# A new order of work at the switch from attention to experts, weight differences on GpSimd, and banks opened without zeros

### What does this kernel compute?

```python
scores = scale * np.matmul(q, k.transpose(0, 1, 3, 2))       # (4, 8, 576, 576)
scores = np.where(block_i >= block_j, scores, -1e9)          # blocks of 64
attn = softmax(scores)
x = (attn @ v).transpose(0, 2, 1, 3).reshape(2304, 512)
p = domain_probs / (domain_probs.sum(-1, keepdims=True) + 1e-9)
for e in range(4):
    h = np.maximum(x @ w1[e], 0.0)                           # 512 -> 1024
    out += p[:, e:e + 1] * (h @ w2[e])                       # 1024 -> 512
```

### What was edited?

In the ninth turn of the loop the four first differences of `w2` go from VectorE (`w2_sums(0)`) to GpSimd; the low parts of the sums (`sums_lo_of(0)`), made before the three `h_lo` parts so far, are made after them; the splits of w1 and w2, `h_sums` and the casts on ScalarE take other places. `down(0, ...)` takes its products in the order 1, 2, 3, 7, 6, 4, 5 and waits for `sums_ready` only ahead of product 7. In all of the four blocks, the first matmul into a bank wrote 512 columns, the second half of them from a block of zeros; now it writes its own 256 columns with `start`, and the first matmul of the other half adds to what `start` has opened.

```diff
-        B12, B11, B22, B21, T1, T2, T3, T4, ZERO = range(9)
+        B12, B11, B22, B21, T1, T2, T3, T4 = range(8)
...
+        FIRST_PRODUCTS = ((1, A11, B11), (2, A12, B21), (3, S4, B22), (7, S3, T3), (6, S2, T2), (4, A22, T4), (5, S1, T1))
...
 GpSimd
-            nc.gpsimd.memset(w2_hi[0][:, ZERO, :].bitcast(F32), 0.0).then_inc(zeros_ready, 1)
...
+            def first_w2_sums():
+                raw = w2_raw[0]
+                pool.wait_ge(w2_loaded[0], 16)
+                nc.gpsimd.tensor_tensor(raw[:, T1, :], raw[:, B12, :], raw[:, B11, :], ALU.subtract).then_inc(w2_summed, 1)
...
                 if t > 0:
                     scale_tail(t - 1)
+                if t > 2:
+                    x_lo_of(t - 3)
                 if t == PAIRS:
                     widen_inverse(t - 1)
-                if t > 2:
-                    x_lo_of(t - 3)
+                    first_w2_sums()
...
 ScalarE
                 if now:
                     exp(t, 0)
+                if not now:
+                    x_hi_of(t - 3)
                 if before:
                     transposed_hi(t - 1, 3, 0)
+                if not now:
+                    w1_hi_of(1)
...
                 else:
                     w2_hi_of(0)
-                    w1_hi_of(1)
+                    h_hi_of(0, 0)
                 if before:
                     move_output(1, t - 1, 0)
...
                 else:
-                    h_hi_of(0, 0)
+                    sums_hi_of(0)
                 if before:
                     move_output(2, t - 1, 1)
...
-            sums_hi_of(0)
             h_hi_of(0, 1)
+            h_hi_of(0, 2)
             x_hi_of(PAIRS - 2)
             x_hi_of(PAIRS - 1)
...
 VectorE
                 if not now:
+                    h_sums(0, 0)
                     transposed_lo(t - 1, 4, 0)
                     transposed_lo(t - 1, 4, 1)
...
                 else:
-                    h_sums(0, 0)
-                    w2_sums(0)
+                    w1_lo_of(1)
+                    w2_lo_of(0)
                 if before:
                     add_output(1, t - 1, 0)
...
-            w1_lo_of(1)
             hidden(0, 1)
+            h_sums(0, 1)
             add_output(2, PAIRS - 1, 1)
             scale_output(PAIRS - 1)
-            h_sums(0, 1)
-            w2_lo_of(0)
-            sums_lo_of(0)
             for part in range(3):
                 h_lo_of(0, part)
+            sums_lo_of(0)
...
 TensorE, down(s, first, end)
-                    if s < STAGES:
+                    if 0 < s < STAGES:
                         pe.wait_ge(sums_ready, s + 1)
...
-                for n, (p, a, w) in enumerate(PRODUCTS[first:end]):
+                for p, a, w in (PRODUCTS if s > 0 else FIRST_PRODUCTS)[first:end]:
+                    if s == 0 and p == 7:
+                        pe.wait_ge(sums_ready, 1)
...
                         for m, (x, y) in enumerate(((h_lo, w2_hi), (h_hi, w2_lo), (h_hi, w2_hi))):
-                            words, moving = slice(t * HD, (t + 1) * HD), y[r][:, w, :]
-                            begins = i == 0 and t == 0 and m == 0
-                            if begins and rows > 1:
-
-                                words, moving = slice(0, rows * HD), y[r][:, w:ZERO + 1:ZERO - w, :]
-                            last = nc.tensor.matmul(banks[:, P_BANK[p], words], x[r][:, a, tokens], moving, start=begins,
+
+                            last = nc.tensor.matmul(banks[:, P_BANK[p], words], x[r][:, a, tokens], y[r][:, w, :],
+                                                    start=i == 0 and t == 0 and m == 0,
                                                     stop=i == STAGES - 1 and t == rows - 1 and m == 2)
```

More of the change, by code:

```diff
@@ L103, in place_w2 @@
         def place_w2(r, top):
-            w2_hi[r], top = place(f"w2_hi{r}", [P, 9, HD], F32R, top)
+            w2_hi[r], top = place(f"w2_hi{r}", [P, 8, HD], F32R, top)
             w2_raw[r], _ = place(f"w2_raw{r}", [P, 8, HD], F32, top)
@@ L220, in block_attention_moe @@
         sums_kept = sem("sums_kept")
-        zeros_ready = sem("zeros_ready")
         w2_summed = sem("w2_summed")
@@ L507, in split_first_w1 @@
                                         ALU.subtract).then_inc(w1_ready, 1)
+            def first_w2_sums():
+                raw = w2_raw[0]
+                pool.wait_ge(w2_loaded[0], 16)
+                nc.gpsimd.tensor_tensor(raw[:, T1, :], raw[:, B12, :], raw[:, B11, :], ALU.subtract).then_inc(w2_summed, 1)
+                nc.gpsimd.tensor_tensor(raw[:, T3, :], raw[:, B22, :], raw[:, B12, :], ALU.subtract).then_inc(w2_summed, 1)
+                pool.wait_ge(w2_summed, 1)
+                nc.gpsimd.tensor_tensor(raw[:, T2, :], raw[:, B22, :], raw[:, T1, :], ALU.subtract).then_inc(w2_summed, 1)
+                pool.wait_ge(w2_summed, 3)
+                nc.gpsimd.tensor_tensor(raw[:, T4, :], raw[:, T2, :], raw[:, B21, :], ALU.subtract).then_inc(w2_summed, 1)
             sum_gates()
@@ L571, in sums_hi_of @@
                 act.wait_ge(w2_summed, 4 * (s + 1))
-                nc.scalar.copy(w2_hi[r][:, T1:ZERO, :], w2_raw[r][:, T1:, :]).then_inc(sums_hi_done, 1)
+                nc.scalar.copy(w2_hi[r][:, T1:, :], w2_raw[r][:, T1:, :]).then_inc(sums_hi_done, 1)
             def h_hi_of(s, part):
@@ L624, in _ @@
                     transposed_hi(t - 1, 3, 1)
-                if t > 2:
+                if t > 2 and now:
                     x_hi_of(t - 3)
@@ L677, in _ @@
                     h_hi_of(s, 1)
-                if not plain(s):
+                if s > 0 and not plain(s):
                     h_hi_of(s, 2)
@@ L767, in sums_lo_of @@
                 dve.wait_ge(sums_hi_done, s + 1)
-                nc.vector.tensor_tensor(w2_lo[r][:, T1:, :], w2_raw[r][:, T1:, :], w2_hi[r][:, T1:ZERO, :].bitcast(F32),
+                nc.vector.tensor_tensor(w2_lo[r][:, T1:, :], w2_raw[r][:, T1:, :], w2_hi[r][:, T1:, :].bitcast(F32),
                                         ALU.subtract).then_inc(sums_ready, 1)
@@ L1149, in down @@
                     pe.wait_ge(w2_ready, s + 1)
-                    if s < STAGES:
+                    if 0 < s < STAGES:
                         pe.wait_ge(sums_ready, s + 1)
-                    else:
+                    elif s > 0:
                         pe.wait_ge(sums_loaded[r], 32 * ((s - STAGES) // 2 + 1))
@@ L1158, in down @@
                         pe.wait_ge(x_scaled, PAIRS)
-                        pe.wait_ge(zeros_ready, 1)
-                for n, (p, a, w) in enumerate(PRODUCTS[first:end]):
+                for p, a, w in (PRODUCTS if s > 0 else FIRST_PRODUCTS)[first:end]:
+                    if s == 0 and p == 7:
+                        pe.wait_ge(sums_ready, 1)
                     pe.wait_ge(h_ready, 2 * s + sums(s) + (1 if a < A12 else 2 if a < S1 else 3))
@@ L1170, in down @@
                         tokens = slice(t * P, (t + 1) * P)
+                        words = slice(t * HD, (t + 1) * HD)
                         for m, (x, y) in enumerate(((h_lo, w2_hi), (h_hi, w2_lo), (h_hi, w2_hi))):
-                            words, moving = slice(t * HD, (t + 1) * HD), y[r][:, w, :]
-                            begins = i == 0 and t == 0 and m == 0
-                            if begins and rows > 1:
-                                words, moving = slice(0, rows * HD), y[r][:, w:ZERO + 1:ZERO - w, :]
-                            last = nc.tensor.matmul(banks[:, P_BANK[p], words], x[r][:, a, tokens], moving, start=begins,
+                            last = nc.tensor.matmul(banks[:, P_BANK[p], words], x[r][:, a, tokens], y[r][:, w, :],
+                                                    start=i == 0 and t == 0 and m == 0,
                                                     stop=i == STAGES - 1 and t == rows - 1 and m == 2)
```

### What did one profiled run look like?

One profiled execution on the slowest core, in us unless ns is written; L12 is line 12 of the kernel. 1 busy time (PEld: TensorE's weight loads), 2 busy tenths in 40 slices (PEclk: granted clock), 3 DMA queues, 4 the chain that ended last, 5 costly groups with the idle time before them and its releaser, 6 DMA issues.

```text
span 977.9 us, 16466 instructions
## 1 busy us (share of the span) xinstructions
PE 958.0 (98%) x6342; PEld 853.5 (87%) x6342; DVE 754.7 (77%) x1268; ACT 504.9 (52%) x938; POOL 163.6 (17%) x207
## 2 busy tenths in 40 slices
PE   8999999989999999999999999999999999999998
PEld 6888888879999899999999898998989989998787
DVE  6999999899999998676666866766777667676664
ACT  6999999854454554333333434434434434434443
POOL 8788888700000000000000000000000000000000
PEclk9999999999999999999999999999999999999999
DMA  3343334038566567876666677656667756656553
GB/s 105 86 136 87 84 86 144 14 119 265 177 198 221 185 199 249 253 224 207 202 193 203 215 235 231 211 180 208 218 195 217 239 190 195 210 170 200 179 170 127
DMA packets 71006, 176.79 MB, mean 181 GB/s; under 512 B 27024, under 2 KB 27536, under 8 KB 70928
## 3 DMA queue, kind: packets, MB, share of 16 engines
q1 hardware_dynamic: 70928, 175.73, 57.6%
HBM read 154.18 MB, written 21.53 MB: 180 GB/s over the span
## 4 chain that ended last, share of the span: by engine, by line
PE 80%; ACT 8%; DVE 6%; issue 4%; DMA 2%; POOL 0%; ACTq 0%; DVEq 0%; POOLq 0%
PE banks L1038 39%; PE banks L1177 33%; ACT probs L542 3%; PE banks L1139 3%; DMA w_raw<-w 2%; ACT x_moved L553 2%; DVE pT_lo L708 2%; PE banks L998 2%; ACT pT_hi L548 2%; PE banks L1019 1%; DVE neg_max L688 1%; DVE x_sum L726 1%; PE banks L979 1%; DVE x_sum L718 1%; DVE w_lo L749 1%
## 5 line engine op out<-in xcount | busy, mean ns | idle before, releaser
L589 ACT CAST h_hi<-h_sum 128x512 fp32r<-128x512 f32 (+2 forms) x224 | 145.9, 652 | 330.7 <-DVE h_sum L792 199.6
L1177 PE MATMUL banks<-w_hi,h_lo 128*128 128x256 f32 (+1 forms) x896 | 256.1, 286 | 2.0 <-DVE h_lo L823 2.0
L1177 PE MATMUL banks<-w_hi,h_hi 128*128 128x256 f32 x896 | 253.5, 283 | 0.0
L1177 PE MATMUL banks<-w_lo,h_hi 128*128 128x256 f32 x896 | 253.4, 283 | 0.0
L1038 PE MATMUL banks<-x_lo,w_hi 128*128 128x512 f32 (+1 forms) x640 | 238.0, 372 | 0.6 <-DVE h_sum L792 0.5
L1038 PE MATMUL banks<-x_hi,w_lo 128*128 128x512 f32 (+1 forms) x640 | 236.9, 370 | 0.0
L1038 PE MATMUL banks<-x_hi,w_hi 128*128 128x512 f32 (+1 forms) x640 | 235.4, 368 | 0.0
L792 DVE SCALAR_TENSOR_TENSOR h_sum<-banks,gate 128x512 f32<-128x512 f32 (+1 forms) x160 | 101.8, 636 | 127.1 <-PE banks L1038 126.6
L1177 PEld LDWEIGHTS banks<-w_hi,h_lo 128*128 128x128 f32 x896 | 171.3, 191 | 7.3 <-issue 2.3
L1177 PEld LDWEIGHTS banks<-w_lo,h_hi 128*128 128x128 f32 x896 | 171.4, 191 | 4.8
L1177 PEld LDWEIGHTS banks<-w_hi,h_hi 128*128 128x128 f32 x896 | 171.3, 191 | 1.2
(11 more groups left out here) (93 smaller groups left out, 1164.9 us busy)
## 6 DMA issues: line engine op xcount, KB each, us to landing
w_raw<-w SPq DMA_DIRECT2D x160, 512.0 KB, 3.8
w_hi<-sums_d SPq DMA_DIRECT2D x48, 512.0 KB, 5.8
w_lo<-sums_d SPq DMA_DIRECT2D x48, 512.0 KB, 6.6
qk_raw<-qk SPq DMA_DIRECT2D x15, 608.0 KB, 3.8
sums_d<-w_hi SPq DMA_DIRECT2D x16, 512.0 KB, 5.8
sums_d<-w_lo SPq DMA_DIRECT2D x16, 512.0 KB, 6.9
v_raw<-v SPq DMA_DIRECT2D x32, 160.0 KB, 3.0
gate<-gates_d SPq DMA_DIRECT2D x16, 256.0 KB, 6.6
```

Of the source, the lines that this page charges most:

```text
L589: nc.scalar.copy(h_hi[r][:, first:end, 0:half], h_sum[r][:, first:end, 0:half]).then_inc(h_hi_done, 1)
L1177: last = nc.tensor.matmul(banks[:, P_BANK[p], words], x[r][:, a, tokens], moving, start=begins, stop=i == STAGES - 1 and t == rows - 1 and ...
```

### How fast was the old version?

| what | value |
|---|---|
| median of 3 executions | 982.5 us (977.29 to 982.54) |
| the profiled execution: its own time, its span | 979.74 us, 977.9 us |
| busy share of PE, DVE, ACT, POOL | 98%, 77%, 52%, 17% |
| granted TensorE clock | 0.999 of full speed |
| chain that ended last | PE 80%, ACT 8%, DVE 6%, issue 4%, DMA 2% |
| L1177, 2688 matmuls of the seven products | 286, 283 and 283 ns each in their three groups |
| PE busy in 200 to 210 us | 7.69 us |
| PE busy in 210 to 220 us, and in each 10 us after it up to 300 | 10.00 us |
| DVE busy in 210 to 220 us | 9.64 us |
| L506, POOL, subtraction of 128x1024 at 188.73 us | 2.39 us |
| L567 and L562, ACT, casts of w2 and w1 of 128x1024 at 198.14 and 199.09 us | 1.06 us each |

### What was expected?

TensorE was taken to bound the kernel on both sides of the switch; 2.55 us there and 2.4 us from 21 openings sum to 5.0 us, 982.5 to 977.5 us, stated as 976.5 us, range 971 to 981 us.

### What happened to the run time?

Change in run time: -0.44%.

| | before | changed |
|---|---|---|
| median of 17 executions each | 977.67 us (976.4 to 982.54) | 973.77 us (972.54 to 977.6) |
| ratio to before, with 95% interval | | 0.9956 (0.9944 to 0.9967) |
| the profiled execution: its span | 977.9 us | 970.8 us |

The ratio, 0.9956, is 4.3 us of 977.67 us; the two medians themselves differ by 3.9 us. The kernel became faster by almost half a per cent. Two of the first three readings of the kernel before (982.54, 982.5 and 977.29 us) lay high; with fourteen more its median is 977.67 us.

What follows compares the result with a forecast made beforehand.

Steps and rivals of the forecast that it cites:

- The term of the switch: From attention to experts: TensorE gets at most 1.9 + 0.65 = 2.55 us earlier at up(2, 0).
- that of the openings: Opening matmuls outside the first block: 0.11 us less for each of 21, 2.4 us, all on TensorE's path.
- TensorE would start the products without a wait and 0.7 us earlier still: At the switch: the 1.96 us wait for h_lo goes, and two waits of 0.4 us ahead of it shrink.
- Not all of it is kept: Stages after the switch: VectorE is full, so TensorE keeps at most 2.55 us and waits for VectorE for the rest.
- VectorE ends stage 0 about 1.9 us earlier: Stage 0: VectorE gains only about 1.9 us, since the low sums were moved and not removed.
- 0.65 us of slack: Stage 1: VectorE's hidden(1, 1) ends at 216.69 us, TensorE's up(2, 0) starts at 217.34 us; 0.65 us between.
- GpSimd takes about 0.6 us for each difference: w2's four differences moved to GpSimd: about 0.6 us each, scaled from its 2.39 us for 128x1024.
- the way to the slower side: GpSimd's differences come late, w2's low part waits, attention's last steps start some 3 us later: about 984 us; no chance given.
- 21 openings give 2.4 us: Blocks after the first: an opening matmul takes 0.12 us instead of 0.23 us, together 2.4 us on TensorE's path.
- TensorE is busy without a gap from 210 us on: Outside the switch, only work taken from TensorE itself can shorten the time.
- The level: Stated time: 982.5 less 5 is 977.5 us, put at 976.5 us as two of three earlier readings lie high.

### Why was the forecast right, and where its terms were off?

The forecast was 976.5 us, a gain of 5.0 us and half a per cent, from two causes: TensorE's idle time at the switch, and cheaper opening matmuls. The measured ratio is 0.9956, 4.3 us, and the medians differ by 3.9 us. Both causes were right. The term of the switch, 2.55 us, was too large by 0.8 us; that of the openings, 2.4 us, held.

**The main cause.** Two independent savings of TensorE's time, of like size. With only the openings changed the kernel took 975.2 us beside 978.24 us (ratio 0.9964), with only the order and GpSimd's part changed 976.25 us beside 978.24 us (ratio 0.9982). These are 3.0 and 2.0 us, 5.0 us together; 0.4 us of that is the first block's openings, which shorten the switch in the old order and are hidden in the new one, and the rest of the distance to 4.3 us is inside the intervals. In the trace the switch and the two stages behind it became 1.74 us shorter, and the long part from stage 2 to the last block 2.07 us.

**TensorE would start the products without a wait and 0.7 us earlier still, since two small waits ahead of them shrink too.** Right in the main: the wait of 1.96 us for the first low part of h is gone, and the first product came 2.86 us earlier by the clock of the trace, 2.49 us if the 0.37 us by which the ninth turn began earlier are taken off. The forecast makes it 1.96 and 0.7 us, 2.66 us. Of the two small waits, the one of 0.35 us for `h_sum` went, but the one for the transposed probabilities grew from 0.38 to 0.57 us: in VectorE's program `h_sums(0, 0)`, 0.43 us, now stands ahead of what it waits for. And a small wait was not foreseen: 0.29 us ahead of product 7, for the low parts of the sums, which now come last on VectorE. It cost nothing, since TensorE waited longer than that for VectorE two steps on.

**Not all of it is kept.** Right, and it is why the switch gave 1.74 us where TensorE had 2.49 us in hand: VectorE is full in stage 1, and TensorE waited 0.82 us for `hidden(1, 1)`, the step whose result `up(2, 0)` needs. With `hidden(1, 1)` put ahead of w2's low parts in stage 1 that wait was gone and the stretch another 1.08 us shorter in the trace; a gain in the time itself is not shown (973.28 beside 973.76 us, with intervals that overlap). With the slower openings put back beside the new order, TensorE waited 0.39 us at that place and started as early, so that the seven openings of the first block were hidden, as the forecast had them inside the bound.

**VectorE ends stage 0 about 1.9 us earlier, and 0.65 us of slack come on top, 2.55 us in all.** This is the term that was mis-sized. `hidden(1, 1)` started at 214.29 us instead of 216.00 us, 1.71 us earlier and 1.34 us without the 0.37 us of the start. The four differences of 0.42 us, about 1.4 us from start to start, did leave VectorE. What the other 0.5 us was to be made of, the forecast does not say; idle time of VectorE did not go away to give it. From the first `hidden` step of stage 0 to that of stage 1 it stood idle for 0.79 and 0.28 us before, and for 0.52 and 0.48 us in the changed kernel. The 0.48 us come ahead of the scaling of attention's last output and are there in all five traces with the differences on GpSimd; what is waited for there stays open.

The slack was too large as well: 0.15 us of the 0.65 us pass between the end of VectorE's instruction and TensorE's start (214.97 to 215.12 us), so that 0.50 us was left. With only the openings changed, up to `up(2, 0)` exactly 0.50 us was gained. 1.34 and 0.50 us are 1.84 us; up to `up(2, 0)` 1.85 us were measured. Up to `up(2, 1)` it was 1.74 us; most of the difference is the restart after a wait: the first matmul after a wait takes 0.31 us from start to start instead of 0.23 us.

**GpSimd takes about 0.6 us for each difference.** It took 0.74 us: the estimate scaled 2.39 us for 1024 columns down to 256 without a fixed part. The last ended at about 197.8 us, and w2's low part on VectorE began at 200.22 us, so nothing waited for it and the way to the slower side, attention's last steps some 3 us later, did not come about. (That way was priced at about 984 us; 982.5 and 3 us less 2.4 us for the openings would be 983 us.) The Trainium skill, "GPSIMD Engine Reference", section "Elementwise — side-by-side cycle accounting", gives 1.96 times VectorE's time for a two-input add of 2048 float32; here it is 2.39 against 1.22 us for 1024 columns, 1.96 times, and 0.74 against 0.42 us for 256, 1.8 times.

**21 openings give 2.4 us.** The steps in the trace are 0.12 us instead of 0.23 us, as forecast: added up over the 21, they were 4.87 us before, where 21 steps of 0.12 us are 2.5 us. And the part of the kernel that holds the 21 became 2.07 us shorter in one pair of traces and 1.88 us in another. Six traces without the zeros have 655.98 to 656.64 us there, the two with them 658.12 and 658.50 us. The term was right within that scatter. The Trainium skill, "PSUM — Partial Sum Buffer", section "The four PSUM rules", says that the first matmul of a group clears status bits over its whole bank, so that a later one finds its columns unwritten and overwrites them; that is what lets the second half go without zeros. No trace here shows these bits; the times show only that the openings became cheaper, with no cost seen elsewhere.

**TensorE is busy without a gap from 210 us on.** This holds up to the last block only. There TensorE waited 4.2 us in all for w2's low part in the kernel before, 1.6 us at the longest. The change does not touch it, so the sum did not suffer, but outside the switch there was more to win than by work taken from TensorE.

**The level.** 976.5 us was worked out from a median of 982.5 us out of three executions, leaning only a little to the lowest of them. Over 17 executions the kernel before took 977.67 us, and the changed one 973.77 us. So the absolute forecast was 2.7 us too high, although the gain was forecast 0.7 us too large by the ratio and 1.1 us by the medians: that the stated time came as near as it did owes something to the lean towards the lowest reading.

### What carries over to other kernels?

When a wait of the bounding engine is removed, follow the engine that it waited for through the next two or three stages, and count as kept only what that engine too has got earlier; its slack there, less the passage from its end to the other's start (0.15 us here), is what comes on top. Moving a piece of its work behind the awaited result moves the wait on; moving it to another engine, or putting the result that is awaited next ahead of work that is not, takes it away. A gain on an engine in a stretch where it never waits can be read straight off the steps between its starts; here the 21 openings were worth what the steps said, within the scatter of the traces.

### What did the runs show of the hardware?

GpSimd and VectorE slow each other where both read two operands from SBUF. With four more differences on GpSimd at 207.7 to 212.4 us, VectorE's subtraction of 128x256 took 0.93 us instead of 0.42 us and that of 128x1024 1.76 us instead of 1.22 us, while GpSimd's took up to 1.60 us instead of 0.74 us. Where only two of them met, the one that began first kept its time (1.22 us on VectorE at 207.34 us, 0.74 us on GpSimd at 209.12 us) and the second was longer. The same four differences at 194.8 to 197.8 us took 0.74 us each, and VectorE's instructions there, all of which read one operand from PSUM, were not longer (0.69 and 0.68 us). The Trainium skill, "SBUF — State Buffer", section "SBUF: two separate sides", says that the two share a port pair, held by one for a whole instruction, and that VectorE needs it with two SBUF inputs; the rows agree with where it happens and with which of the two is held up.

When TensorE waited for VectorE's `h_sum` ahead of `up(2, 0)`, it started 0.14 to 0.15 us after the end of VectorE's instruction in six traces of kernels with that wait. The first matmul of 512 columns after it took 0.31 us from start to start (215.12 to 215.43 us in the changed kernel), the next ones 0.23 us.

The waits of TensorE for w2 in the last block were 1.7 to 4.2 us from trace to trace, 1.7 and 3.6 us in two kernels that are the same there. In these waits alone single traces differ by up to 2.5 us, more than half of what the change gains, so the traces were compared by stretches and not by their spans.
